# Regrouping a pair's output pieces and ScalarE's order around the spare copy

## The diff under test

Of the four late pieces, two stay behind the sixth product, p5, and two are issued behind the seventh, p3. On ScalarE, the square of the late part of the pair before, and in a block's second pair the copy of the finished half of the block before, are issued ahead of the spare copy s1; before, the square came behind s1 and the copy ahead of the high half of g.

```diff
-PIECES1 = {"p6": 1, "p4": 3, "p5": 4}
+PIECES1 = {"p6": 1, "p4": 3, "p5": 2, "p3": 2}
...
                 if n1:
                     relu(n1 - 1, 3)
+                    square(n1 - 1, 1)
+                if p == 1 and T:
+                    copy_y(T - 1, 1)
                 spare(s1, "p1", c11_ready, n1, n, n1 % 2, s1_ready)
-                if n1:
-                    square(n1 - 1, 1)
-                else:
+                if n1 == 0:
                     w1_copy_both(2)
                     w1_high(1)
                 spare(s7, "p7", c22_ready, n1, n, 3, s7_ready)
...
                     xc_high(T, "p5")
-                if p == 1 and T:
-                    copy_y(T - 1, 1)
                 if n1:
                     g_high(n1 - 1, 1)
                 relu(n1, 0)
```

## The computation

```python
x = (v @ softmax(kn.T @ qn / tau)).reshape(6016, 256)
# first layer, 256 -> 2048 -> 256
h = x @ w_in
g = where(h >= 1, h, where(h <= -1, 0, (h + 1) ** 2 / 4))
x = g @ w_out
# second layer, 256 -> 1536 -> 256
xn = x / sqrt(mean(x * x, -1) + 1e-6) * rms_g
a = xn @ w_gate
out = (a * sigmoid(a) * (xn @ w_val)) @ w_out2
```

## Where the time went without the edit

| what | value |
|---|---|
| median time of three runs | 1084.71 us (1084.62 to 1086.07) |
| time of the profiled execution, and its span | 1085.74 us, 1083.6 us |
| granted TensorE clock, mean | 0.998 |
| busy share of the span: TensorE, VectorE, ScalarE | 97%, 86%, 76% |
| chain that ended last: TensorE, VectorE, ScalarE, issue | 52%, 23%, 13%, 11% |
| costliest wait before a group of matmuls | first matmul of an output piece (L1653), 20.1 us, of it 19.9 for `g_lo` |

### Its profile

How to read it: one execution, slowest core, us unless ns; L and a number is a source line. 1 busy time by engine, 2 the same in 40 slices (tenths; PEclk the granted TensorE clock), 3 DMA queues, 4 the chain that set the end, 5 groups by cost and what they waited for, 6 DMA issues and landing times.

```text
span 1083.6 us, 14659 instructions
## 1 busy us (share of the span) xinstructions
PE 1046.6 (97%) x4984; PEld 503.9 (47%) x4984; DVE 928.4 (86%) x1373; ACT 822.0 (76%) x1148; POOL 39.8 (4%) x43
## 2 busy tenths in 40 slices
PE   9989999999999999999999999999999999999998
PEld 8854344434434434444444444444444444444565
DVE  6988998998898998889999998887888788787765
ACT  6679898889889889989898767557657656656655
POOL 0360000000000000000011100000000000000000
PEclk9999999999999999999999999999999999999999
DMA  9911202201211201003214001102012011011012
GB/s 356 309 25 19 80 1 60 52 26 44 54 40 39 35 1 40 1 1 98 59 50 125 16 1 40 28 13 76 18 20 59 1 20 32 23 20 20 2 20 54
DMA packets 112698, 53.50 MB, mean 49 GB/s; under 512 B 85616, under 2 KB 100592, under 8 KB 112624
## 3 DMA queue, kind: packets, MB, share of 16 engines
q1 hardware_dynamic: 112480, 52.32, 17.3%
q10 hardware_dynamic: 144, 0.26, 0.1%
HBM read 40.24 MB, written 12.32 MB: 49 GB/s over the span
## 4 chain that ended last, share of the span: by engine, by line
PE 52%; DVE 23%; ACT 13%; issue 11%; POOL 0%; ACTq 0%; DVEq 0%; POOLq 0%
PE ps L1633 10%; PE ps L1635 10%; PE ps L1634 10%; PE ps L1676 4%; PE ps L1677 4%; PE ps L1675 4%; DVE h_sb L1006 4%; PE ps L1711 4%; ACT q_sb L653 3%; ACT q_sb L659 3%; DVE g_lo L1022 3%; DVE h_sb L1016 2%; ACT g_hi L588 2%; DVE h_sb L1012 2%; DVE h_sb L1013 2%
## 5 line engine op out<-in xcount | busy, mean ns | idle before, releaser
L588 ACT ACTIVATE s<-ps 128x512 f32<-128x512 f32 (+1 forms) x360 | 200.3, 583 | 20.6 <-PE ps L1635 19.3
L1633 PE MATMUL ps<-xc_hi,wc_hi 128*128 128x512 f16 (+1 forms) x504 | 188.9, 375 | 2.8 <-ACT s L588 1.6
L1635 PE MATMUL ps<-xc_hi,wc_lo 128*128 128x512 f16 (+1 forms) x504 | 188.8, 375 | 0.0
L1634 PE MATMUL ps<-xc_lo,wc_hi 128*128 128x512 f16 (+1 forms) x504 | 188.8, 375 | 0.0
L1653 PE MATMUL ps<-g_hi,wo_hi 128*128 128x512 f16 (+1 forms) x384 | 144.9, 377 | 20.1 <-DVE g_lo L1022 19.9
L588 ACT ACTIVATE h_hi<-cg 128x512 f16<-128x512 f32 (+1 forms) x144 | 88.8, 620 | 86.1 <-DVE cg L1128 75.2
L1654 PE MATMUL ps<-g_lo,wo_hi 128*128 128x512 f16 (+1 forms) x384 | 144.2, 376 | 0.0
L1655 PE MATMUL ps<-g_hi,wo_lo 128*128 128x512 f16 (+1 forms) x384 | 144.1, 375 | 0.0
L588 ACT ACTIVATE g_hi<-h_sb,sc 128x1024 f16<-128x1024 f32 (+1 forms) x96 | 108.3, 1128 | 44.8 <-DVE h_sb L1013 31.9
L1022 DVE SCALAR_TENSOR_TENSOR g_lo<-h_sb,sc,g_hi 128x1024 f16<-128x1024 f32 (+1 forms) x96 | 120.3, 1253 | 24.3 <-ACT g_hi L588 24.0
L1107 DVE SCALAR_TENSOR_TENSOR h_lo<-h_hi,cg 128x512 f16<-128x512 f16 (+1 forms) x144 | 97.4, 676 | 23.2 <-ACT h_hi L588 21.9
(11 more groups left out here) (176 smaller groups left out, 1573.9 us busy)
## 6 DMA issues: line engine op xcount, KB each, us to landing
y_scratch<-y_sb SPq DMA_DIRECT2D x10, 512.0 KB, 3.0
xraw<-y_scratch SPq DMA_DIRECT2D x10, 512.0 KB, 4.4
out_dram<-outT_sb SPq DMA_DIRECT2D x80, 64.0 KB, 1.9
vstage<-in_v_dram SPq DMA_DIRECT2D x64, 64.0 KB, 2.3
qk_sb<-in_q_dram SPq DMA_DIRECT2D x7, 512.0 KB, 12.5
qk_sb<-in_k_dram SPq DMA_DIRECT2D x7, 512.0 KB, 13.1
wo_raw<-in_moe_w_out_dram SPq DMA_DIRECT2D x7, 512.0 KB, 9.7
w_in_raw<-in_moe_w_in_dram SPq DMA_DIRECT2D x4, 512.0 KB, 9.8
```

Source lines behind the costliest of these rows:

```text
L588: return nc.scalar.activation(dst, src, ACT.Copy, **kw)
L1633: nc.tensor.matmul(dst, w_h, x_h, start=p in ("p1", "p2", "p7"), stop=False, skip_group_check=True)
L1634: nc.tensor.matmul(dst, w_h, x_l, start=False, stop=False, skip_group_check=True)
L1635: nc.tensor.matmul(dst, w_l, x_h, start=False, stop=True, skip_group_check=True).then_inc(made[p], 1)
```

## Expected

The prediction took a loop on ScalarE and VectorE to pace the first stage, with TensorE following. It put 7 us plus 4 to 5 us at +10 us, nothing off for eased waits: 1095 us, range 1081 to 1101.

## Timing with the edit

The edit cost 2.3% of the run time.

The changed kernel takes 1110.09 us (median of four runs, 1109.44 to 1110.90) against 1084.85 us for the kernel before, run beside it: a ratio of 1.0231, with a 95% interval of 1.0213 to 1.0248. It is slower by 25.2 us.

The account below looks back on a forecast made before the run.

Parts of the forecast that it names:

- the moved pieces bring nothing: First stage, TensorE: many of the 19.9 us of waits for g's low half shrink, but the loop returns them at another piece.
- the order on ScalarE lengthens the loop: ScalarE and VectorE loop pacing g's low halves: the late square ahead of the spare copy delays the next combination; +10 us.
- The ordinary pair's term: Pairs without the finished half: combination near 344.4 instead of 344.20; 0.2 us in perhaps half of 48 pairs, 4 to 5 us.
- The finished half's term: Pairs with the finished half: square and copy put g's high copy some 1.4 us later; five pairs, 7 us.
- the other side: Late waits for g's low half themselves pace the loop: up to half of 19.9 us goes, near 1076 us; faster, chance 0.22.

## Review

### Why the prediction was right in direction and too small

The prediction was slower, 1095 us with a range up to 1101; the kernel took 1110.09 us. The main cause of the outcome is the square of the late part, issued on ScalarE ahead of the spare copy s1, for which VectorE's first combination and TensorE's fourth product wait: with the regrouping and the square moved, and the finished half's copy left at its old place, the kernel took 1104.36 us against 1085.92, 18.4 us of the 25.2. With the regrouping and the copy moved and the square left behind the spare copy it took 1088.19.

**That the moved pieces bring nothing: right.** The prediction said that many of TensorE's waits for the low half of g would shrink, and that the rest of a loop over ScalarE and VectorE would bring the wait back at another piece. With the pieces moved alone the time was 1086.01 us against 1085.92, and those waits were 19.7 us against 19.9. That nothing is gained came true; the way there did not. The waits neither shrank nor moved: at the first late piece they were 14.8 us against 14.7 before.

**That the order on ScalarE lengthens the loop: right.** ScalarE's order moved alone took 1111.66 us, as long as the whole change. The Trainium skill, in "PSUM — Partial Sum Buffer", section "Engine vs sequencer instructions", says that ScalarE's queue is strictly first in, first out. The trace agrees: in an ordinary pair after the change, the last matmul of p1 started at 267.32 us and ended by 267.70, and the spare copy of p1 began only at 268.65, when relu and the square of 1.15 us were through.

**The ordinary pair's term: the step that failed.** For the pairs without the finished half, the prediction put the loss at 0.2 us in half of the 48 pairs, 4 to 5 us in all. They cost 14 to 15 us: of the 25.2 us, the five pairs with the finished half account for about 7 and a slower TensorE clock for 3.4 (both below). The 0.2 us was read from one pair, a block's third: the end of the spare copy with a square put ahead of it, less the start of VectorE's first combination, which there comes 1.49 us after the start of the spare copy (342.71 and 344.20 us). In a block's first pair it comes 0.83 us after it:

```profile
322.01 0.58 ACT L588 ACTIVATE s<-ps 128x512 f32<-128x512 f32 x1
...
322.84 0.69 DVE L1006 TENSOR_TENSOR h_sb<-ps,s 128x512 f32<-128x512 f32 x1
```

There the same working gives 0.87 us. Done at each of the 42 ordinary pairs in the trace of the kernel before, and added up where it is positive, it gives 14.8 us; that this comes so near to the measured sum is in part chance, since it leaves out what one pair hands on to the next. So the size of the term failed, through one pair that stood for all. Its count roughly held: in a block after the change, three ordinary pairs grew, by 0.39, 0.86 and 0.75 us, and the three in which VectorE has most side work kept their length, as the prediction said they would.

**A second wait, not priced.** The prediction looked only at VectorE's first combination, which reads the spare copy. TensorE's fourth product, p6, waits for that copy as well, since it may not add into the bank before the copy has been taken from it. With the regrouping and the square moved, p6 waited 46 times in the 48 pairs, 37.2 us in all, where it had waited 5 times and 4.0 us before. The waits for the low half of g fell by 15.4 us (19.9 to 4.5) at the same time, because TensorE came later to those pieces; 33.2 less 15.4 is 17.8 us, close to the 18.4 measured. VectorE's combinations waited for spare copies as well, 16.7 us in 26 places, where they had not before. Both are released by the same copy (at 347.08 and 347.10 us in one pair), and no run delays one without the other, so how the loss divides between the two is not shown. The chain that ended last goes through p6: after the whole change it steps from a spare copy to p6 32 times, and to a combination twice. A wait alone is no loss: in one ordinary pair (p6 at 269.28 us) p6 waited 0.29 us, and the step into that pair was no longer than before (10.53 us before, 10.19 after, 10.51 with the copy put back and p6 still waiting 0.28).

**The finished half's term: right in size, with a second cost that was not foreseen.** The prediction gave 7 us for five pairs of 1.4 us, for the square and the copy together. Over such a pair, from VectorE's first maximum of the late part in the pair ahead of it to that in the pair behind it, it took 21.14 us before (239.06 to 260.20) and 22.55 after (247.32 to 269.87): 1.41 us more. The copy's share of it is about half: from one such pair to the next it took 88.00 us in the block without a fall of the clock (p6 at 259.10 and 347.10), and 87.32 with the copy put back and the square moved (255.89 to 343.21), so 0.68 us, 3.4 us for five pairs. What came on top is TensorE at half clock behind two of the five long waits: each of two blocks with such a fall took 89.68 us (169.42 to 259.10, and 347.10 to 436.78) where the one without took 88.00, so 2 times 1.7 us. Both together make the some 6.8 us that the copy's move cost behind the square. Without the square ahead of it, the copy cost only some 2.3 us.

**The sum and the other side.** The two terms add up to 11 to 12 us, and the prediction put +10. With 14 to 15 us for the ordinary pairs, and the clock, the sum is the measured 25 us. The way to a faster kernel was that the waits for the low half pace the loop, so that removing them pays. These waits did fall, to 3.6 us, and the kernel was slower; but they fell because TensorE came later, so this alone does not test that theory. What speaks against it is that the regrouping, which was to ease them, left both the waits and the time as they were.

### What to carry to other kernels

When an instruction is moved ahead of another on an engine that works in order, list everything that waits for what is pushed back, on every engine, and price each wait at every repetition: here one pair, in which the reader comes late, gave 0.2 us, and the same reading over all ordinary pairs gives 14.8 us where some 5 had been put. A wait that disappears is no gain if the engine was only made to arrive later; add up all waits of that engine in the stretch, before and after. An engine that is 97% busy by the profile can still be led by a loop through two others; the chain of waits tells which instructions are links of it, and one change of order can put an instruction of 1.15 us between a copy and the engines that wait for it.

### What the runs showed of the hardware

Equal waits had unequal prices. The windows of the changed kernel behind the long waits of three blocks (busy time and count by engine, then PEclk, the granted TensorE clock):

```profile
169.30:172.80 3.50, 3.38 (x9) 1.27 (x10) 2.01 (x3) 2.30 (x4) 0.00 (x0) 0.57 0.42 154
259.00:262.50 3.50, 3.40 (x16) 1.57 (x17) 2.90 (x5) 2.51 (x5) 0.00 (x0) 1.00 0.40 150
347.00:350.60 3.60, 3.50 (x9) 1.32 (x10) 2.01 (x3) 2.28 (x4) 0.00 (x0) 0.54 0.38 146
```

TensorE had waited 2.01, 2.00 and 2.01 us in front of them. Behind the first and the third it ran at about half clock, the 1.2 GHz level: 9 matmuls in about 3.5 us where the second stretch holds 16 at 2.4 GHz. Behind the fourth and fifth of these waits (2.00 and 1.74 us) the granted clock stayed at 1.00. In the timeline of the third, matmuls start 0.42 us apart and then 0.22:

```profile
348.23 0.63 PE L1652 MATMUL ps<-g_hi,wo_hi 128*128 128x512 f16 x1
348.65 0.63 PE L1653 MATMUL ps<-g_lo,wo_hi 128*128 128x512 f16 x1
...
350.74 0.38 PE L1652 MATMUL ps<-g_hi,wo_hi 128*128 128x512 f16 x1
350.96 0.38 PE L1653 MATMUL ps<-g_lo,wo_hi 128*128 128x512 f16 x1
```

With the finished half's copy put back, the waits there are 1.00 us and the clock is full in the stretches around the same places:

```profile
168.00:173.00 5.00, 4.44 (x21) 1.97 (x21) 3.61 (x5) 4.57 (x7) 0.00 (x0) 1.00 0.17 60
342.00:348.00 6.00, 4.92 (x22) 1.98 (x21) 4.20 (x6) 5.55 (x8) 0.00 (x0) 1.00 0.27 101
```

The Trainium skill, in "TensorE: Matmul & The Clock Gate", section "What's actually happening", says that the reduced clock is the default state and that activity releases the engine from it. The trace agrees with the two levels: the clock fell behind a wait and came back under steady matmuls. Why it fell behind the first and third of these waits and not behind the others, these runs do not show. The block does not decide it: with ScalarE's order moved alone, the five waits were 2.23 us (four) and 1.89 us, and the clock fell behind the first and the fourth (0.54 from 168.60 to 172.20 us, 0.66 from 434.00 to 439.00).
